# Attention, soft MoE and FFN in one kernel: the order of the head, and filler matmuls in three waits

## The edit

Five things are changed. u is loaded as one row of 384 in its own order and not as two rows by sets, by ScalarE's queue and not by SyncE's, and v of the first two units goes to ScalarE's queue as well; SyncE's queue is left with w, r, k and v of the other units, and has the last third of w1 for two experts behind them, ahead of phi. The copy of w into the tables (`wpow`) is made by ScalarE. The products r·u·k of units 0 and 1 are all on GpSimd, unit after unit, and no longer wait for anything of VectorE; TensorE turns r of unit 1 ahead of the tables. `k_to_nat(0)`, the scaled k of unit 0, stays behind these products. Filler matmuls are added in three places: five after `turn_k(1, 1, 1)`, two ahead of the wait for `D_DENCOLS`, two behind the product of `slot_parts`, ahead of the experts.

```diff
@@ SyncE
-                    if first:
-                        load_w1([g], slice(2, KD))
-                    elif not last:
+                    if not first and not last:
                         load_w1([2 * (c - 1) + g], slice(0, 2))
...
             load_r(0, 0)
-            for rev in range(2):
-                sp.dma_start(u_row[:, rev], u_sets[rev].broadcast_to([P, H // 2, D])).then_inc(u_loaded, 16)
-            load_v(0, 0)
+            load_k(0, 1)
             load_r(0, 1)
-            load_k(0, 1)
             load_v(0, 1)
+            load_w1(range(2), slice(2, KD))
             sp.wait_ge(cleared, 3)
@@ GpSimd
-            pool.wait_ge(u_loaded, 32)
+            pool.wait_ge(u_loaded, 16)
+            pool.wait_ge(k_loaded[0], LOADED)
             for un in range(2):
                 pool.wait_ge(r_turned, un + 1)
-                pool.tensor_tensor(r_raw[:, :, un, :, 0:D], r_raw[:, :, un, :, 0:D], u_row[:, :], ALU.mult
-                                   ).then_inc(ru_done, 1)
-            pool.wait_ge(ruk_done, 1)
-            pool.wait_ge(k_loaded[0], LOADED)
-            pool.wait_ge(ru_done, 2)
-            pool.tensor_tensor(r_raw[:, :, 1, :, 0:D], r_raw[:, :, 1, :, 0:D], k_raw[:, :, 1], ALU.mult).then_inc(ruk_done, 1)
+                ruk = r_raw[:, :, un, :, 0:D]
+                pool.tensor_tensor(ruk, ruk, u_sets, ALU.mult).then_inc(ru_done, 1)
+                pool.wait_ge(ru_done, un + 1)
+                pool.tensor_tensor(ruk, ruk, k_raw[:, :, un], ALU.mult).then_inc(ruk_done, 1)
@@ TensorE
             turn_k_first()
+            turn(banks[7], r_pair_raw(1), ident_swap).then_inc(r_turned, 1)
             pe.wait_ge(tables_done, 3)
...
             attend(0, 0)
-            turn(banks[7], r_pair_raw(1), ident_swap).then_inc(r_turned, 1)
             pe.wait_ge(pads_set, 3)

             turn_k(1, 1, 1)
+            keep_clock_up(5)
...
             slot_in(5).then_inc(pe_step, 1)
-
+            keep_clock_up(2)
             pe.wait_ge(dve_step, D_DENCOLS)
...
             m.then_inc(pe_step, 1)
+            keep_clock_up(2)
@@ VectorE
             for rows, cols in halves:
-                m = dve.tensor_copy(wpow[rows, 0, 0, :].rearrange("p (rev e) -> p rev e", rev=2), cols)
-            m.then_inc(powers, 1)
...
             for n in range(6):
-                dve.wait_ge(powers, 3 if n == 0 else 3 + 2 * n)
+                dve.wait_ge(powers, 2 + 2 * n)
+                if n == 0:
+                    dve.wait_ge(w_copied, 1)
...
-            dve.wait_ge(ru_done, 1)
-            dve.tensor_tensor(r_raw[:, :, 0, :, 0:D], r_raw[:, :, 0, :, 0:D], k_raw[:, :, 0], ALU.mult).then_inc(ruk_done, 1)
             bonus_of(0, r_raw[:, :, 0, :, 0:D])
@@ ScalarE
+            load(act, k_raw, k_dram, 0, 0, k_loaded)
             act.wait_ge(const_set, 5)
             act.activation(exp_warm[:, :], ident[:, 0:1], ACT.Exp)
-            act.wait_ge(powers, 16)
+            act.dma_start(u_row[:, :, :].rearrange("p h d -> p (h d)"), u_flat.broadcast_to([P, DM])).then_inc(u_loaded, 16)
+            act.wait_ge(w_loaded, 32)
+            for rows, cols in w_halves:
+                m = act.copy(wpow[rows, 0, 0, :].rearrange("p (rev e) -> p rev e", rev=2), cols)
+            m.then_inc(w_copied, 1)
+            load(act, v_sb, v_dram, 0, 0, v_loaded)
+            act.wait_ge(powers, 15)
```

More of the change, by code:

```diff
@@ L96, in attention_moe_ffn_kernel @@
         k_raw = place("k_raw", [P, 2, B, H // 2, D], F32)
-        u_row = place("u_row", [P, 2, H // 2, D], F32)
+        u_row = place("u_row", [P, H, D], F32)
+        u_sets = u_row[:, :, :].rearrange("p (i rev) d -> p rev i d", rev=2)
         k_table = place("k_table", [P, H, D], F32)
@@ L231, in attention_moe_ffn_kernel @@
         w_loaded = sem("w_loaded")
+        w_copied = sem("w_copied")
         phi_loaded = sem("phi_loaded")
@@ L328, in attention_moe_ffn_kernel @@
         w_cols = w.rearrange("h d -> d h")
-        u_sets = u.rearrange("(o i rev) d -> rev o i d", o=1, rev=2)
+        u_flat = u.rearrange("h d -> (h d)").rearrange("(o n) -> o n", o=1)
         phi_rows = phi.rearrange("(half two q d) s -> half two d q s", q=2, half=2, two=2)
@@ L339, in attention_moe_ffn_kernel @@
         LOADED = 3 * 16
-        DECAY_SET = 18
+        DECAY_SET = 17
         PE_TOP_T, PE_TOP_ROWS, PE_SLOT_IN, PE_DEN, PE_SLOT_T = range(1, 6)
@@ L359, in attention_moe_ffn_kernel, with load @@
         EARLY_CHUNKS = CHUNKS - 1
+        def load(eng, out, x, c, g, loaded):
+            bs, t0 = slice(2 * g, 2 * g + 2), c * P
+            even, odd = (x[rev, bs].rearrange("b t i d -> t b i d") for rev in range(2))
+            eng.dma_start(out[:, 0, bs, :, 0:D], even[t0:t0 + P]).then_inc(loaded[g], 16)
+            eng.dma_start(out[0:HP, 1, bs, :, 0:D], odd[t0 + HP:t0 + P]).then_inc(loaded[g], 16)
+            eng.dma_start(out[HP:P, 1, bs, :, 0:D], odd[t0:t0 + HP]).then_inc(loaded[g], 16)
+        w_halves = [(slice(two * HP, two * HP + HP),
+                     wcol[two * HP:two * HP + HP, :].rearrange("p (e two rev) -> p two rev e", two=2, rev=2)[:, two])
+                    for two in range(2)]
         block = ctx.enter_context(nc.Block())
@@ L365, in _ @@
         def _(sp):
[L366 to L371, removed]
             def load_r(c, g):
-                load(r_raw, r_dram, c, g, r_loaded)
+                load(sp, r_raw, r_dram, c, g, r_loaded)
             def load_k(c, g):
-                load(k_raw, k_dram, c, g, k_loaded)
+                load(sp, k_raw, k_dram, c, g, k_loaded)
             def load_v(c, g):
-                load(v_sb, v_dram, c, g, v_loaded)
+                load(sp, v_sb, v_dram, c, g, v_loaded)
             def load_w1(experts, thirds):
@@ L402, in load_chunk @@
                         load_r(c + 1, g)
-                    if first:
-                        load_w1([g], slice(2, KD))
-                    elif not last:
+                    if not first and not last:
                         load_w1([2 * (c - 1) + g], slice(0, 2))
-                    elif g == 0:
+                    if last and g == 0:
                         load_w1(range(2, E), slice(2, KD))
@@ L524, in products @@
                 pool.wait_ge(k_scaled, un + 1)
-                pool.tensor_tensor(k_raw[:, :, b], k_raw[:, :, b], u_row[:, :], ALU.mult).then_inc(ru_done, 1)
+                pool.tensor_tensor(k_raw[:, :, b], k_raw[:, :, b], u_sets, ALU.mult).then_inc(ru_done, 1)
                 pool.wait_ge(ru_done, un + 1)
                 pool.tensor_tensor(k_raw[:, :, b], k_raw[:, :, b], r_raw[:, :, b, :, 0:D], ALU.mult).then_inc(ruk_done, 1)
-            pool.wait_ge(u_loaded, 32)
+            pool.wait_ge(u_loaded, 16)
+            pool.wait_ge(k_loaded[0], LOADED)
             for un in range(2):
                 pool.wait_ge(r_turned, un + 1)
-                pool.tensor_tensor(r_raw[:, :, un, :, 0:D], r_raw[:, :, un, :, 0:D], u_row[:, :], ALU.mult
-                                   ).then_inc(ru_done, 1)
-            pool.wait_ge(ruk_done, 1)
-            pool.wait_ge(k_loaded[0], LOADED)
-            pool.wait_ge(ru_done, 2)
-            pool.tensor_tensor(r_raw[:, :, 1, :, 0:D], r_raw[:, :, 1, :, 0:D], k_raw[:, :, 1], ALU.mult).then_inc(ruk_done, 1)
+                ruk = r_raw[:, :, un, :, 0:D]
+                pool.tensor_tensor(ruk, ruk, u_sets, ALU.mult).then_inc(ru_done, 1)
+                pool.wait_ge(ru_done, un + 1)
+                pool.tensor_tensor(ruk, ruk, k_raw[:, :, un], ALU.mult).then_inc(ruk_done, 1)
             pool.wait_ge(table_ready, 1)
@@ L982, in _ @@
             dve.memset(tables_T[:, 0, :, HP:HP + 1], 1.0).then_inc(powers, 1)
[L983 to L986, removed]
+            for rows, cols in w_halves:
                 m = dve.reciprocal(wpow[rows, 0, 1, :].rearrange("p (rev e) -> p rev e", rev=2), cols)
-            m.then_inc(powers, 1)
-            for rows, cols in halves:
-                m = dve.tensor_copy(wpow[rows, 0, 0, :].rearrange("p (rev e) -> p rev e", rev=2), cols)
             m.then_inc(powers, 1)
@@ L994, in _ @@
             for n in range(6):
-                dve.wait_ge(powers, 3 if n == 0 else 3 + 2 * n)
+                dve.wait_ge(powers, 2 + 2 * n)
+                if n == 0:
+                    dve.wait_ge(w_copied, 1)
                 dve.tensor_tensor(wpow[:, n + 1, :, :], wpow[:, n, :, :], wpow[:, n, :, :], ALU.mult).then_inc(powers, 1)
-                dve.wait_ge(powers, 4 + 2 * n)
+                dve.wait_ge(powers, 3 + 2 * n)
                 m = 1 << n
@@ L1002, in _ @@
                                   ALU.mult).then_inc(powers, 1)
-            dve.wait_ge(powers, 16)
+            dve.wait_ge(powers, 15)
             for n in range(2):
@@ L1080, in _ @@
             r_to_sbuf(1, banks[7])
-            dve.wait_ge(powers, 17)
+            dve.wait_ge(powers, 16)
             dve.tensor_copy(decay[:, :, :], wpow[:, 7, 0, :].unsqueeze(2).broadcast_to([P, PAIRS, D])
@@ L1287, in y_to_sbuf @@
```

(12 more changed lines are left out.)

## The program it belongs to

```python
def _attn_ref(r, k, v, w, u):
    for t in range(S):
        kt, vt, rt = (k[:, :, t], v[:, :, t], r[:, :, t])
        cur = np.einsum('bhd,bhe->bhde', u[None] * kt, vt)
        y[:, :, t] = np.einsum('bhd,bhde->bhe', rt, state + cur)
        state = w[None, :, :, None] * state + np.einsum('bhd,bhe->bhde', kt, vt)

def _moe_ref(x, phi, w1, w2):
    logits = x @ phi
    d = softmax(logits, over tokens)
    slot_input = (d.T @ x).reshape(E, S_per_e, D)
    slot_out[e] = np.maximum(slot_input[e] @ w1[e], 0.0) @ w2[e]
    return softmax(logits, over slots) @ slot_out

def _moe2_ref(x, w_in, w_out):
    h = x @ w_in
    return np.where(h > 0.0, h, np.exp(np.minimum(h, 0.0)) - 1.0) @ w_out
```

## Baseline

| | |
|---|---|
| time, median of 3 runs | 402.31 us (400.81 to 405.35) |
| time of the profiled execution | 400.42 us |
| its span in the profile | 398.4 us |
| busy, share of the span | TensorE 95%, VectorE 68%, ScalarE 55%, GpSimd 26% |
| mean granted TensorE clock | 0.986 of full |
| first product of scores with v begins | at 16.33 us |
| attention ends, experts begin | 133.94 us |

### Its profile

How to read it: one execution, slowest core, us unless ns; L and a number is a source line. 1 busy time by engine, 2 the same in 40 slices (tenths; PEclk the granted TensorE clock), 3 DMA queues, 4 the chain that set the end, 5 groups by cost and what they waited for, 6 DMA issues and landing times.

```text
span 398.4 us, 11419 instructions
## 1 busy us (share of the span) xinstructions
PE 377.7 (95%) x4361; PEld 335.6 (84%) x4361; DVE 270.1 (68%) x517; ACT 219.4 (55%) x497; POOL 103.6 (26%) x135
## 2 busy tenths in 40 slices
PE   6797999988997899999999999999999999999997
PEld 3686989887884355479999999999999999999996
DVE  5686687876775820399967666766776677677771
ACT  1685778776883122269655546454545454555541
POOL 5686788777750000145400000000000000000000
PEclk9899899999999899999999999999999999999999
DMA  7698899999999999930002001000200020002002
GB/s 137 128 203 189 208 229 234 238 226 233 244 290 401 422 417 406 402 94 15 0 0 82 0 2 62 17 0 0 79 0 0 0 79 0 0 0 81 1 2 79
DMA packets 88192, 51.80 MB, mean 130 GB/s; under 512 B 78816, under 2 KB 83936, under 8 KB 86112
## 3 DMA queue, kind: packets, MB, share of 16 engines
q1 hardware_dynamic: 86064, 50.99, 43.7%
q10 hardware_dynamic: 2096, 0.39, 0.5%
HBM read 45.86 MB, written 4.72 MB: 127 GB/s over the span
## 4 chain that ended last, share of the span: by engine, by line
PE 79%; SPq 6%; DVE 4%; issue 3%; POOL 3%; DMA 2%; ACT 2%; POOLq 0%; DVEq 0%
PE psum L964 16%; PE psum L966 16%; PE psum L965 16%; PE psum L900 6%; PE psum L812 3%; PE psum L591 3%; PE psum L831 3%; PE psum L674 3%; PE psum L631 3%; SPq L369 2%; SPq L370 2%; DMA r_raw<-in_r_dram 2%; PE psum L655 2%; PE psum L644 2%; SPq L371 2%
## 5 line engine op out<-in xcount | busy, mean ns | idle before, releaser
L966 PE MATMUL psum<-w_out_hi,elu_lo 128*128 128x384 f32 x372 | 125.9, 339 | 0.0
L964 PE MATMUL psum<-w_out_hi,elu_hi 128*128 128x384 f32 x372 | 125.8, 338 | 0.0
L965 PE MATMUL psum<-w_out_lo,elu_hi 128*128 128x384 f32 x372 | 125.4, 337 | 0.0
L1395 ACT ACTIVATE exp_h<-psum 128x512 f32<-128x512 f32 x96 | 57.6, 600 | 100.5 <-PE psum L900 100.5
L1246 DVE SCALAR_TENSOR_TENSOR elu<-psum,neg_part 128x512 f32<-128x512 f32 x96 | 66.2, 690 | 57.0 <-ACT neg_part L1382 57.0
L965 PEld LDWEIGHTS psum<-w_out_lo,elu_hi 128*128 128x128 f32 x372 | 69.9, 188 | 3.8
L964 PEld LDWEIGHTS psum<-w_out_hi,elu_hi 128*128 128x128 f32 x372 | 70.4, 189 | 0.0
L966 PEld LDWEIGHTS psum<-w_out_hi,elu_lo 128*128 128x128 f32 x372 | 70.0, 188 | 0.0
L1238 DVE TENSOR_TENSOR elu_lo<-elu,elu_hi 128x512 fp32r<-128x512 f32 x96 | 67.1, 699 | 0.6
L1280 ACT ACTIVATE scores<-ident_wide,bonus 128x128 f32<-128x128 f32 x192 | 58.8, 390 | 6.4 <-DVE bonus L1020 6.3
L1382 ACT ACTIVATE neg_part<-exp_h 128x512 f32<-128x512 f32 x96 | 60.1, 627 | 1.7 <-DVE elu L1246 1.4
(11 more groups left out here) (159 smaller groups left out, 409.2 us busy)
## 6 DMA issues: line engine op xcount, KB each, us to landing
w<-in_moe_w_dram SPq DMA_DIRECT2D x8, 1536.0 KB, 12.5
w_sb<-in_moe_w_dram SPq DMA_DIRECT2D x8, 1024.0 KB, 5.9
out_dram<-out_sb SPq DMA_DIRECT2D x24, 192.0 KB, 1.9
w_sb<-in_moe_w_dram SPq DMA_DIRECT2D x8, 512.0 KB, 6.0
w_out_raw<-in_moe_w_out_dram SPq DMA_DIRECT2D x4, 768.0 KB, 11.8
r_raw<-in_r_dram SPq DMA_DIRECT2D x12, 192.0 KB, 3.2
r_raw<-in_r_dram SPq DMA_DIRECT2D x24, 96.0 KB, 3.2
v_sb<-in_v_dram SPq DMA_DIRECT2D x12, 192.0 KB, 5.2
```

The costliest lines, as they stand in the source:

```text
L964: pe.matmul(acc, hi, w_out_hi[:, f, :], start=(f == 0), stop=False)
L965: pe.matmul(acc, hi, w_out_lo[:, f, :], start=False, stop=False)
L966: m = pe.matmul(acc, lo, w_out_hi[:, f, :], start=False, stop=(f == KF2 - 1))
L1395: act.activation(exp_h[:, f % 2, :], banks[4 + f % RING][:, :], ACT.Exp).then_inc(exp_done, 1)
```

## A guess before measuring

Nothing was busy enough to bound the head, a chain from w to the first product with v. Terms 1.6 + 1.0 + 1.2 = 3.8 us, less 0.2 us, gave 398.7 us, 8 in 10 between 395.8 and 401.8.

## Measured

Change in run time: -1.0%.

Over 20 executions the changed kernel took 399.42 us (median, 394.3 to 403.93); the kernel before, beside it, 403.55 us (397.82 to 409.43). The ratio is 0.9895, with a 95% interval of 0.9864 to 0.9927, which is 4.2 us (1.05%) less. The profiled execution took 397.44 us with a span of 395.7 us. Each kernel's executions spread by 2 to 3 us (standard deviation), so that one profile tells where time can go, but not how often. The ratios leave out the slowest, most disturbed executions of either kernel, which is why they don't always follow the medians.

What follows compares the result with a forecast made beforehand.

Steps and rivals of the forecast that it cites:

- a shorter chain in the head: Head: GpSimd's five operations end at 13.5 us against 15.3, so diagonals and masks of unit 0 end 1.6 us earlier.
- the clock behind the head: Scores of unit 1, at 0.55 of the clock for 2.7 us: five idle products keep it full, giving 1.0 us.
- the clock ahead of the experts: Experts' first 4 us, at a clock of 0.60: four idle products in the waits save 1.2 of up to 1.6 us.
- less 0.2 us: Attention, between head and experts: taken off because later r or k from a nearly full DMA queue can return some gain.
- The clock's part: Behind the head and ahead of the experts: idle products keep the clock full, 1.0 us and 1.2 us.
- The order's part: Head: u in one transfer, r of unit 1 turned early and r u k on GpSimd give 1.6 us.
- The experts' term: Start of the experts: four idle products in waits of half a microsecond save 1.2 us of lost clock.
- The term of the head: Head: GpSimd starts near 8.5 us, ends at 13.5 us; diagonals and masks of unit 0 end near 14.7 us, 1.6 earlier.
- VectorE's copies of w: Head: VectorE loses copies of 1.32 us; only 0.3 us counted, as what held them may hold the next copy.
- GpSimd's lead in the units that follow: After the head: GpSimd is about 3 us ahead, for which nothing was counted.
- the queue to be less than full in the head: DMA queue in the head: spare room there makes moving w1 ahead of phi cheap; no separate size given.
- What the forecast feared: Head and chunks: w1 and ScalarE's issues of v delay first loads and the table's swap, clock falls elsewhere, giving 404 us.

## Afterwards

### Why the prediction was right, and where its terms were off

The forecast was 3.6 us off 402.3 us, made of 1.6 us from a shorter chain in the head, 1.0 us from the clock behind the head and 1.2 us from the clock ahead of the experts, less 0.2 us. Measured were 4.2 us (ratio 0.9895, 0.9864 to 0.9927), and 399.42 us against 398.7 us forecast. The clock's part came out nearly as forecast in total. The order's part came out larger (about 3 us, known only roughly, against 1.6 us) and didn't come by the forecast's steps, so that the total fits this well is partly luck.

**The main cause.** Two parts add up, of similar size. The nine idle products alone, put into the kernel before, gave a ratio of 0.9956 (0.9921 to 0.9990), 1.8 us, where 2.2 us had been forecast. The new order alone gave 0.9852 on six executions and 0.9963 on twelve, together about 0.992 or 3 us, where 1.6 us had been forecast; that share is known only to lie between 1.5 and 6 us. The sum, 4.8 us, is a little more than the 4.2 us of both at once, inside the uncertainty. How the 1.8 us divide between the places isn't known: with the five products in the head taken out of the changed kernel the ratio was 0.9887 (0.9836 to 0.9939), with the four ahead of the experts taken out 0.9941 (0.9894 to 0.9989).

**The clock.** TensorE runs at one of two levels, 2.4 GHz when the granted clock is 1.00 and 1.2 GHz at 0.50, and it fell after pauses: in the kernel before after 2.6 us without a product in the head, and after the short waits ahead of the experts. Over all executions the mean granted clock was 0.984 in the kernel before, 0.993 with the idle products alone, 0.988 with the order alone and 0.995 with both. The product time lost to it is (1 - clock) x 400 us: 6.2 us before and 2.1 us after. That difference of 4.1 us is as large as the whole gain, though not all of it lies on the path. The Trainium skill, page "TensorE: Matmul & The Clock Gate", section "What's actually happening", says that a gate halves the array's clock by how busy the array has been. The stretches with the lower clock agree: over 16.3 to 19 us it was 0.50 or 0.55 in three of the six profiles without the idle products in the head, and 1.00 in all eight with them. The same page of the Trainium skill also says that the point at which it changes differs between runs; here two executions of the very same kernel had 1.00 and 0.81 over 7 to 16 us.

**The experts' term was right in its stage and not in the end.** With the idle products the 96 products with w1 took 10.5 us in each of the nine profiles that had them, and 12.2 us in four of the five that had not: 1.7 us, more than the 1.2 us forecast. At the end little of it was seen: those four idle products alone gave 0.9982 (0.9940 to 1.0025), and taking them away left the median at 398.66 us. The forecast left out what comes next, the loads of w2. In the four profiles in which the products with w1 were slow TensorE never waited for w2; in eight of the ten in which they were fast its weight loads did, 0.7 and 0.8 us in the two profiles of the changed kernel and up to 2.3 us in the others with w2 loaded as usual. From the changed kernel's first profile (who waited for w2: us, times, longest):

```profile
PEld psum L836 <- DMA w<-in_moe_w_dram: 0.7, 1, 0.7
```

The stage of the products with w2 took 11.9 and 12.1 us in the changed kernel's two profiles, against 11.2 to 11.4 us in the four slow ones. So nearly half of the 1.7 us is given back there. With w2 held back until the attention's end the wait was 3.6 us for the weight load and 2.9 us for the product, and the kernel took 401.24 us, ratio 1.0001 (0.9964 to 1.0038).

**The term of the head had the right sign at the end and the wrong steps.** GpSimd was to start near 8.5 us, and started at 9.24 us: the forecast took u for what it waited for, and with u early it waited for the turn of r (its transpose on TensorE), which had moved from 6.87 to 8.43 us. The first product with v was forecast 1.6 us earlier. It was 0.7 us earlier in the two profiles that were compared first, and not at all on average: it began at 15.95 us over the four profiles with the old order of loads and at 15.97 us over the ten with the new one. Seven of these ten were at 15.06 to 15.75 us; in three the wait for r was 1.80 us or longer, the clock was 0.81 over 7 to 16 us, and it began at 16.79 to 17.52 us.

The forecast counted 0.3 us for VectorE's copies of w, since the next copy might be held as they were. That was half right: with the old order and only the experts' idle products added the next copy was the long one (1.10 us), while in the changed kernel it runs at 4.78 us, ahead of GpSimd's fills that begin at 5.30 us, and took 0.22 us. The tables are so 1.7 us earlier (last scaling at 7.27 against 8.93 us), but TensorE has no r before 8.43 us, and the gain is lost in that wait.

**Where the order's gain appears instead.** Means over the four profiles with the old order and the ten with the new one:

| begins at, us | old order | new order | earlier by |
|---|---|---|---|
| first turn of r | 6.89 | 8.40 | -1.5 |
| first product with v | 15.95 | 15.97 | 0.0 |
| GpSimd scales k of unit 2 | 16.83 | 15.58 | 1.2 |
| logits of chunk 0 | 33.18 | 32.21 | 1.0 |
| logits of chunk 1 | 54.08 | 52.21 | 1.9 |

A unit is 128 time steps of one batch, and four units make a chunk. Seven of the ten also have the idle products in the head, one of the four has them, so the last two rows aren't the order's alone. The first 1.0 us goes along with GpSimd's lead in the units that follow, for which the forecast counted nothing. The rest goes along with something that it didn't know of: near 36 us TensorE stops in every profile with no cause shown, for 1.70 to 2.53 us with the old order and for 0.88 to 1.38 us with the new one, on average 1.05 us less (0.88 to 1.16 us in the three without those idle products). In three of the four profiles with the old order the clock was also at 0.50 over 40 to 42 us after it, and in none of the ten with the new one. Both are seen side by side with the order; that they carry its gain to the end is argued, not shown.

**The reason why r comes later** is the order of the loads: SyncE now issues k of the next units right behind r, and ScalarE issues u and v beside it. The forecast took the queue to be less than full in the head. That is so at 16.3 to 19 us (DMA share 0.51 in the kernel before) but not where r is loaded: there it was 0.99 over 2 to 7 us, and 0.90 over 7 to 16 us. With k and v held behind r it was turned at 7.88 us, with the old order at 6.80 to 7.04 us in all four profiles. With only v held it was 8.30 us, which is no different from the rest (8.18 to 9.02 us). The page "DMA: Bandwidth & Descriptors" of the Trainium skill, section "Rules for kernel authors", says that spreading loads over several issuing engines doesn't add bandwidth, as they interleave on the same 16 transfer engines. The measured turn of r agrees. The share of u was not tried.

**What the forecast feared happened in part.** The first loads did come later with the new issues, as the turn of r shows, but the kernel didn't become slower. The 1 MB of w1 ahead of phi is worth nothing by itself (ratio 1.0019, 0.9979 to 1.0059) and costs nothing in the changed kernel: with it put back the kernel took 398.93 us, ratio 0.9922 (0.9884 to 0.9960).

**Open.** Which link turns the order into its 3 us isn't settled, nor what makes TensorE stop near 36 us. The sizes of the single terms are known to about 2 us each, as the executions of one kernel differ by that much. No variant was better than the changed kernel beyond its interval: r ahead of everything gave 0.9871 (0.9833 to 0.9909).

### What to carry to other kernels

Where TensorE waits again and again for short stretches, a few products that nobody reads can pay, if they end before the awaited operand comes; look at the granted clock of the stretch behind the wait, and take its mean over many executions, since one profile shows a low stretch or not by chance. When loads are moved to a second issuing engine, look first at whether the load that starts the chain now lands later. In a head of 16 us a duration read from one profile may be one execution's own (the first product with v began at 15.61 and at 16.93 us in two profiles of one kernel): a second profile is worth more than a finer sum. And when a stage is made faster, look at when the operands of the next one land: here the weight load waited 0.7 to 0.8 us for w2.

### What the runs showed of the hardware that was not expected

- A copy on VectorE of 4 elements a partition can take over 1 us while GpSimd fills tiles: 1.32 us for the two of w in one profile, 1.10 us for the one behind them in another, 0.77 and 0.65 us in the two others with the old order, and 0.17 to 0.22 us in the ten profiles in which it came before the fills. VectorE's products of 8 to 64 elements a partition during the fills took only 0.16 to 0.23 us in the changed kernel's first profile. The page "SBUF — State Buffer" of the Trainium skill tells in its terms ("shared port pair") of ports for which VectorE and GpSimd lock each other out for a whole instruction; these rows agree with it, but no run here took the fills away.
- TensorE stopped for 0.6 to 3.2 us at three places, near 36, 115 and 123 us, with no cause in the profile, the first of them in all fourteen profiles. Ten matmuls added ahead of them made each stop come exactly ten matmuls earlier in its group (after 1 instead of 11 of 16 near 36 us, after 6 instead of 16 near 115 us), so that they lie at fixed places in the stream of instructions. Holding back w2 left the second (2.15 us), and the third wasn't there in that profile, nor in four others. The cause is open.
- After a wait of 1.3 us ahead of the first turn of r the clock stayed at 1.00. In another execution of the same kernel the wait was 1.89 us, the clock was 0.81 over 7 to 16 us, and the first product with v came 1.3 us later (16.93 against 15.61 us).
